# Reworked attention pipeline (more buffers, new order on TensorE and ScalarE), narrower value products, expert tiles of 128 tokens

**Trace summary.** How to read it: one execution, slowest core, us unless ns; L and a number is a source line. 1 busy time by engine, 2 the same in 40 slices (tenths; PEclk the granted TensorE clock), 3 DMA queues, 4 the chain that set the end, 5 groups by cost and what they waited for, 6 DMA issues and landing times.

```text
span 1549.8 us, 20493 instructions
## 1 busy us (share of the span) xinstructions
PE 1389.5 (90%) x6864; PEld 1100.8 (71%) x6864; DVE 855.7 (55%) x1704; ACT 504.8 (33%) x1143; POOL 622.3 (40%) x392
## 2 busy tenths in 40 slices
PE   6898889998869999999689999989969993999899
PEld 3666666666657667666478888888857752999887
DVE  8988988889556766763787777534100003222310
ACT  3444444444313334332343443332211111211222
POOL 5654655556234444442664554422430003121133
PEclk9766766667557999999889999997989995999999
DMA  6000000000007455450310100120159945111000
GB/s 261 27 1 26 26 26 10 16 26 26 26 28 265 145 200 182 143 202 7 118 42 28 53 28 15 31 80 15 48 193 317 323 143 184 41 41 41 0 27 34
DMA packets 72056, 133.42 MB, mean 86 GB/s; under 512 B 4183, under 2 KB 28887, under 8 KB 71712
## 3 DMA queue, kind: packets, MB, share of 16 engines
q1 hardware_dynamic: 66864, 114.33, 21.7%
q0 software_dynamic: 3200, 14.67, 2.5%
q10 hardware_dynamic: 1904, 3.34, 0.6%
HBM read 114.32 MB, written 20.65 MB: 87 GB/s over the span
## 4 chain that ended last, share of the span: by engine, by line
PE 74%; issue 10%; DVE 5%; POOL 5%; DMA 2%; ACT 2%; DVEq 0%; ACTq 0%; SPq 0%; POOLq 0%
PE psS L957 13%; PE psS L941 10%; PE pC L1025 8%; PE psT L949 5%; PE pB L1015 4%; PE pA L1015 4%; DVE m L731 2%; DVE wk L740 2%; PE pA L1077 2%; PE pA L1078 2%; PE pC L986 2%; POOL sc L390 2%; PE pA L1079 2%; PE pA L1063 2%; PE pA L1065 2%
## 5 line engine op out<-in xcount | busy, mean ns | idle before, releaser
L390 POOL TENSOR_SCALAR sc<-sc,m 128x576 f32<-128x576 f32 x144 | 249.0, 1729 | 378.7 <-DVE m L731 370.3
L731 DVE MAX8 m<-wk 128x8 f32<-128x576 f32 x432 | 310.2, 745 | 0.7
L957 PEld LDWEIGHTS psS<-vb,pT 128*128 128x128 f32 (+1 forms) x1440 | 230.5, 232 | 98.4 <-PE psS L941 41.6
L957 PE MATMUL psS<-vb,pT 128*128 128x130 f32 (+1 forms) x1440 | 281.4, 343 | 7.1 <-ACT pT L492 3.4
L941 PE MATMUL psS<-qk 64*128 64x288 f32 (+1 forms) x576 | 226.1, 524 | 21.0 <-ACT sc L480 12.2
L740 DVE MATCH_REPLACE8 wk<-m,wk 128x576 f32<-128x576 f32 x288 | 213.8, 742 | 0.0
L392 POOL TENSOR_TENSOR ex<-sc,ex 128x576 f32<-128x576 f32 x144 | 202.8, 1408 | 12.0
L731 DVE MAX8 m<-sc 128x8 f32<-128x576 f32 x144 | 108.8, 756 | 153.4 <-ACT sc L480 149.3
L941 PEld LDWEIGHTS psS<-qk 64*128 64x128 f32 (+1 forms) x576 | 119.8, 230 | 87.4 <-ACT sc L480 32.5
L949 PE MATMUL psT<-cs,ex 128*128 128x128 f32 x576 | 117.0, 337 | 63.5 <-POOL ex L392 63.1
L501 ACT ACTIVATE xu<-psS 128x65 f32<-128x65 f32 (+1 forms) x128 | 28.8, 225 | 396.9 <-PE psS L957 396.9
(11 more groups left out here) (145 smaller groups left out, 2260.0 us busy)
## 6 DMA issues: line engine op xcount, KB each, us to landing
w1b<-in_w SPq DMA_DIRECT2D x13, 2048.0 KB, 8.2
w2b<-in_w SPq DMA_DIRECT2D x13, 2048.0 KB, 9.4
w1c<-in_w SPq DMA_DIRECT2D x4, 2048.0 KB, 8.6
w2c<-in_w SPq DMA_DIRECT2D x4, 2048.0 KB, 9.9
wr<-in_wg SPq DMA_DIRECT2D x24, 256.0 KB, 3.1
wr<-in_wv SPq DMA_DIRECT2D x24, 256.0 KB, 3.3
wor<-in_wo SPq DMA_DIRECT2D x6, 1024.0 KB, 9.8
qk<-in_qx SPq DMA_DIRECT2D x16, 352.0 KB, 3.4
```

The source lines that it names most:

```text
L390: nc.gpsimd.tensor_scalar(sc[p % 3][:, :], sc[p % 3][:, :], m8[p % 3][:, TOPK - 1:TOPK], None, ALU.is_ge).then_inc(mask_ready, 1)
L731: nc.vector.max(m8[p % 3][:, 8 * r:8 * r + 8], (wk[p % 2] if r else sc[p % 3])[:, :]).then_inc(done, 1)
L957: last = nc.tensor.matmul(psO[:, 0:2 * D + 2], pT[par][0:k, c, :], vb[hh][0:k, c, :, :].rearrange("p b d -> p (b d)"), start=c == 0, stop= ...
```

**Timings so far.**

| what | value |
| --- | --- |
| median of 3 runs | 1546.07 us (1535.36 to 1555.13) |
| profiled execution, span | 1549.8 us |
| TensorE matmul busy | 1389.5 us (90%) |
| VectorE busy | 855.7 us (55%) |
| GpSimd busy | 622.3 us (40%) |
| ScalarE busy | 504.8 us (33%) |

**Reference program.**

```python
# attention: B, H, S, D = 4, 8, 576, 64; top_k = 32
scores = scale * np.matmul(q, k.transpose(0, 1, 3, 2))
kth = np.partition(scores, -top_k, axis=-1)[..., -top_k:-top_k + 1]
scores = np.where(scores >= kth, scores, -1e9)
attn = softmax(scores);  x = attn @ v              # -> tokens 2304 x 512
# experts: 8 of them, w1 (512 x 1024), w2 (1024 x 512)
do_compute = (x @ w_skip) > 0
e_idx = np.argmax(xc @ w_gate, axis=1)             # xc = x[do_compute]
y[mask] = gate_w[mask, None] * (np.maximum(xc[mask] @ w1[e], 0) @ w2[e])
x[do_compute] = xc + y
# gated layer: w_gate, w_val (512 x 1536), w_out (1536 x 512)
out = (silu(x @ w_gate) * (x @ w_val)) @ w_out
```

**Modification.** The scores get 6 buffers, the exponents 3. In a window TensorE makes the scores first and then turns the probabilities, and it no longer waits for the scores before the value product; ScalarE takes the exponent before it copies the turned probabilities, and copies a tile's output one window later. The turned probabilities lie in two neighbouring PSUM banks and are copied by one instruction, with the exponents' tail padded by zeros that GpSimd writes at the start; the value product lies in the second of these banks. It takes only the values of the tile's own sequence (65 columns), and for the mixed tile two products of 64 queries, each in one column half of the array. Expert tiles hold 128 tokens in place of 96, at most 16 of them in place of 20. Some buffers are shared to make room (`r_sm`, `us`, `yg`). The first body is taken out of the hardware loop.

```diff
 WP = 3
 WC = FC // WP
-XS = 96
+XS = 128
 XT = TOK // XS
-MT = XT + NE
+MT = (TOK + NE * (XS - 1)) // XS
 SLOTS = MT * XS
 TB = 3
 NB = TOK // TB
 QW = S + P
+SB = 6
 NEG = -3.0e38
 SCALE = float(D) ** -0.5
...
         qk = [sb(f"qk{i}", [P, QW + S]) for i in range(2)]
         vb = [sb(f"vb{i}", [P, KC, 2, D + 1]) for i in range(2)]
-        sc = [sb(f"sc{i}", [P, S]) for i in range(3)]
-        ex = [sb(f"ex{i}", [P, S]) for i in range(2)]
+        sc = [sb(f"sc{i}", [P, S]) for i in range(SB)]
+        ex = [sb(f"ex{i}", [P, KC * P]) for i in range(3)]
         wk = [sb(f"wk{i}", [P, S]) for i in range(2)]
-        m8 = [sb(f"m8{i}", [P, TOPK]) for i in range(3)]
+        m8 = [sb(f"m8{i}", [P, TOPK]) for i in range(SB)]
         ngm = [sb(f"ngm{i}", [P, 1]) for i in range(2)]
         pT = [sb(f"pT{i}", [P, KC, P]) for i in range(2)]
...
         psS = ctx.enter_context(nc.psum_tensor("psS", [P, 2, 512], F32))
-        psT = ctx.enter_context(nc.psum_tensor("psT", [P, 512], F32))
-        psU = ctx.enter_context(nc.psum_tensor("psU", [P, 512], F32))
-        psO = psS[:, 1, 512 - 2 * (D + 1):512]
+        psTU = ctx.enter_context(nc.psum_tensor("psTU", [P, 2, 512], F32))
+        psT = psTU[:, 0, :]
+        psTf = psTU[:, :, :].rearrange("p b f -> p (b f)")
+        psO = psTU[:, 1, 256:256 + 2 * (D + 1)]
         pA = ctx.enter_context(nc.psum_tensor("pA", [P, 512], F32))
         pB = ctx.enter_context(nc.psum_tensor("pB", [P, 512], F32))
...
             pool.dma_start(ys[SLOTS:SLOTS + 1, :], zeros[0:1, 0, :]).then_inc(scratch_zeroed, 16)
+            for i in range(3):
+                nc.gpsimd.memset(ex[i][:, S:KC * P], 0.0).then_inc(pads_zeroed, 1)
+
             def mask(n, p):
...
                 pool.wait_ge(kth_ready, n + 1)
                 settled(pool, pool_seat)
-                nc.gpsimd.tensor_scalar(sc[p % 3][:, :], sc[p % 3][:, :], m8[p % 3][:, TOPK - 1:TOPK], None, ALU.is_ge).then_inc(mask_ready, 1)
+                nc.gpsimd.tensor_scalar(sc[p % SB][:, :], sc[p % SB][:, :], m8[p % SB][:, TOPK - 1:TOPK], None, ALU.is_ge).then_inc(mask_ready, 1)
                 pool.wait_ge(mask_ready, n + 1)
-                nc.gpsimd.tensor_tensor(ex[p % 2][:, :], sc[p % 3][:, :], ex[p % 2][:, :], ALU.mult).then_inc(probs_ready, 1)
+                nc.gpsimd.tensor_tensor(ex[p % 3][:, 0:S], sc[p % SB][:, :], ex[p % 3][:, 0:S], ALU.mult).then_inc(probs_ready, 1)
             def scatter(q):
...
             def copy_scores(n, p):
                 act.wait_ge(scores_ready, n + 1)
-                wait(act, probs_ready, n - 2)
-                nc.scalar.activation(sc[p % 3][:, :].rearrange("p (a b) -> p a b", a=2), psS[:, :, 0:S // 2], ACT.Copy).then_inc(scores_copied, 1)
+                wait(act, probs_ready, n - SB + 1)
+                nc.scalar.activation(sc[p % SB][:, :].rearrange("p (a b) -> p a b", a=2), psS[:, :, 0:S // 2], ACT.Copy).then_inc(scores_copied, 1)
             def exponent(n, p):
                 act.wait_ge(rowmax_ready, n + 1)
-                nc.scalar.mul(ngm[p % 2][:, :], m8[p % 3][:, 0:1], -SCALE).then_inc(negmax_ready, 1)
-                wait(act, probsT_ready, n - 1)
+                nc.scalar.mul(ngm[p % 2][:, :], m8[p % SB][:, 0:1], -SCALE).then_inc(negmax_ready, 1)
+                wait(act, probsT_ready, n - 2)
                 act.wait_ge(negmax_ready, n + 1)
-                nc.scalar.activation(ex[p % 2][:, :], sc[p % 3][:, :], ACT.Exp, bias=ngm[p % 2][:, :], scale=SCALE).then_inc(exp_ready, 1)
+                nc.scalar.activation(ex[p % 3][:, 0:S], sc[p % SB][:, :], ACT.Exp, bias=ngm[p % 2][:, :], scale=SCALE).then_inc(exp_ready, 1)
             def copy_probsT(n, p):
                 act.wait_ge(probsT_ready, n + 1)
-                nc.scalar.activation(pT[p % 2][:, 0:KC - 1, :], psT[:, :].rearrange("p (c q) -> p c q", q=P), ACT.Copy)
-                nc.scalar.activation(pT[p % 2][0:KL, KC - 1, :], psU[0:KL, 0:P], ACT.Copy).then_inc(probsT_copied, 1)
+                nc.scalar.activation(pT[p % 2][:, :, :].rearrange("p c q -> p (c q)"), psTf[:, 0:KC * P], ACT.Copy).then_inc(probsT_copied, 1)
             def copy_out(n, h, t):
...
                     nc.scalar.activation(xu[:, t, ds(h, 1), :], psO[:, o:o + D + 1].unsqueeze(1), ACT.Copy).then_inc(out_copied, 1)
-            def body(b, h0, last, fill):
+            def body(b, h0, first, last, fill):
                 for p in WINDOWS:
                     if not (last and p + 1 >= BODY):
                         copy_scores(b + (p + 1), p + 1)
-                    copy_probsT(b + (p - 2), p - 2)
                     if not (last and p >= BODY):
                         exponent(b + p, p)
-                    copy_out(b + (p - 2), h0 + (p - 2) // NT, (p - 2) % NT)
+                    if not (first and p == 2):
+                        copy_out(b + (p - 3), h0 + (p - 3) // NT, (p - 3) % NT)
+                    copy_probsT(b + (p - 2), p - 2)
                     fill(p - 2)
+                if last:
+                    copy_out(b + (BODY - 1), h0 + 1, NT - 1)
             def router_tiles(q, ts):
...
             copy_scores(2, 2)
             exponent(1, 1)
-            with act.Fori(0, ITS - 1) as it:
-                body(it * BODY, it * 2, False, lambda w: None)
-            body((ITS - 1) * BODY, (ITS - 1) * 2, True, lambda w: None)
+            body(0, 0, True, False, lambda w: None)
+            with act.Fori(1, ITS - 1) as it:
+                body(it * BODY, it * 2, False, False, lambda w: None)
+            body((ITS - 1) * BODY, (ITS - 1) * 2, False, True, lambda w: None)
...
                 settled(dve, dve_seat)
                 done = rowmax_ready if r == 0 else kth_ready if r == 3 else dve_pass[p % 2]
-                nc.vector.max(m8[p % 3][:, 8 * r:8 * r + 8], (wk[p % 2] if r else sc[p % 3])[:, :]).then_inc(done, 1)
+                nc.vector.max(m8[p % SB][:, 8 * r:8 * r + 8], (wk[p % 2] if r else sc[p % SB])[:, :]).then_inc(done, 1)
             def remove(n, n2, p, r):
...
             def turn_probs(n, p):
-                par = p % 2
                 pe.wait_ge(probs_ready, n + 1)
-                for c in range(KC - 1):
-                    nc.tensor.transpose(psT[:, c * P:(c + 1) * P], ex[par][:, c * P:(c + 1) * P], ident)
-                nc.tensor.transpose(psU[0:KL, 0:P], ex[par][:, (KC - 1) * P:S], ident).then_inc(probsT_ready, 1)
+                for c in range(KC):
+                    if c == KC - 1:
+                        wait(pe, out_copied, n)
+                    last = nc.tensor.transpose(psTf[:, c * P:(c + 1) * P], ex[p % 3][:, c * P:(c + 1) * P], ident)
+                last.then_inc(probsT_ready, 1)
             def attend(n, p):
                 hh, t, par = (p % BODY) // NT, p % NT, p % 2
                 pe.wait_ge(probsT_copied, n + 1)
+                o = int(t > MID)
                 for c in range(KC):
-                    k = P if c < KC - 1 else KL
-                    last = nc.tensor.matmul(psO[:, 0:2 * D + 2], pT[par][0:k, c, :], vb[hh][0:k, c, :, :].rearrange("p b d -> p (b d)"), start=c == 0, stop=c == KC - 1)
+                    if t == MID:
+                        for g in range(2):
+                            last = nc.tensor.matmul(psO[64 * g:64 * g + 64, g * (D + 1):(g + 1) * (D + 1)], pT[par][:, c, 64 * g:64 * g + 64],
+                                                    vb[hh][:, c, g, :], start=c == 0, stop=c == KC - 1)
+                    else:
+                        last = nc.tensor.matmul(psO[:, o * (D + 1):(o + 1) * (D + 1)], pT[par][:, c, :], vb[hh][:, c, o, :], start=c == 0, stop=c == KC - 1)
                 last.then_inc(out_ready, 1)
...
                 for p in WINDOWS:
                     x = p + 2
+                    if not (last and x >= BODY):
+                        scores(b + x, x, loads + 48 * (x // BODY + 1) if x % NT == 0 else None)
                     turn_probs(b + (p - 2), p - 2)
                     fill(p - 2)
-                    if not (last and x >= BODY):
-                        scores(b + x, x, loads + 48 * (x // BODY + 1) if x % NT == 0 else None)
-                    if x % NT > MID and not (last and x >= BODY):
-                        pe.wait_ge(scores_ready, b + (x + 1))
                     attend(b + (p - 2), p - 2)
...
             pe.wait_ge(const_ok, 2)
+            pe.wait_ge(pads_zeroed, 3)
             scores(0, 0, 48)
             scores(1, 1)
             scores(2, 2)
             scores(3, 3)
-            with pe.Fori(0, ITS - 1) as it:
+            body(0, 0, False, lambda w: None)
+            with pe.Fori(1, ITS - 1) as it:
                 body(it * BODY, it * 48, False, lambda w: None)
             body((ITS - 1) * BODY, (ITS - 1) * 48, True, lambda w: None)
```

More of the change, by code:

```diff
@@ L123, in build @@
         r_sl = sb("r_sl", [P, NT, NE])
-        r_sm = sb("r_sm", [P, NT, NE])
         r_st = sb("r_st", [P, NT])
@@ L150, in build @@
                 wl = [sb(f"wl{i}", [P, 2, DC, P], F32R, r2) for i in range(2)]
```

(21 more changed lines are left out.)

**Predicted.** VectorE and TensorE share the bound in the lone attention, TensorE limits beside experts and gated layer. Terms: 1546 - 25 - 28 - 10 + 15 - 20 + 5 = 1483, put at 1495 us for overlap, range 1450 to 1540.

**After the run.** The kernel now needs 0.87% more time.

The changed kernel takes 1559.58 us, the median of 18 runs (1553.6 to 1564.77), against 1546.74 us before (1535.36 to 1559.27, 18 runs): a ratio of 1.0087 with a 95% interval of 1.0067 to 1.0108. It is slower by a little under one per cent. Its profiled execution has a span of 1557.5 us. Every trace shows one execution.

The account below looks back on a forecast made before the run.

Parts of the forecast that it names:

- the first stage gets faster by 25 us: Lone attention, 0 to 400 us: deeper buffers and the earlier exponent give back half of VectorE's 46 idle us, 25 off.
- The rival named: Lone attention: TensorE idles during the copy, keeps the low clock, 72 windows grow about 1 us, near 1560; no own chance.
- The value product saves 0.4 us a window: Second stage's 72 windows: 65 columns for 130 cut the value product from 1.58 to 1.2 us, 28 us off.
- Expert tiles of 128 add 15 us beside the attention and 5 in half 1: Experts: wider tiles slow the hidden products, 15 us more beside attention, and add only about 5 us in half 1.
- The late expert goes, 20 us off: Between windows: one late expert starved VectorE 26.6 us; it goes if no expert exceeds 128 tokens, 20 us off.
- Expert and gated work covers the copy, 10 us off: Second stage: expert or gated work on TensorE covers ScalarE's copy between turning and value product, some 10 us off.

**Why the prediction was wrong.**

The forecast was 1495 us (1450 to 1540), faster by over 2% with a chance of 0.66; the kernel took 1559.58 us for 1546.74 before, a ratio of 1.0087 (1.0067 to 1.0108).

**The main cause.** In the lone attention the new order on TensorE (scores, turning, wait for ScalarE's copy, value product) and the value product of 65 columns together hold TensorE at half rate. A tile's four score instructions take 2.29 us at half rate and under 1.3 at full; they were at full rate in about 30 of 67 places before and in 4 of 64 after. That stage ends at 472.6 us in place of 411.1, and the 61 us lost there are more than the 51 won beside the experts and the gated layer. To get the time back, either part put back is enough: with the probabilities turned first the kernel took 1479.58 us, with 130 columns in the new order 1482.28, with both 1469.27. With 130 columns for the plain tiles alone it took 1481.22, with 130 for the mixed tile alone 1559.72, so the plain tiles' product is the partner.

The two remedies work in different ways. With 130 columns the idle copy stays, a window at half rate is even longer (6.80 us for 6.66), and the full rate is back in about 36 of 65 places. With the probabilities turned first the idle copy is gone, a window at half rate takes 5.61 us, and the full rate is there in only about 19 of 66. At 1.05 us for each of the 71 windows the shorter window is worth, as an estimate, 75 of the 90 us by which that stage shrinks (472.6 to 382.2 us), the rest being windows at full rate.

**The step that failed: the first stage gets faster by 25 us.** The prediction took VectorE's idle time there (46 of 400 us) as something that deeper buffers would give back, and left TensorE's rate as it was. It had the row for the danger, TensorE busy 348.3 of 400 us at a granted clock of 0.72: windows alternated between 4.82 us at VectorE's pace and 6.24 to 6.36 at half rate. The durations show this; the printed clock alone does not, for it was wrong for 160 us in the kernel after. What the stage takes is the mixture. The change did shorten TensorE's instructions a little, but 8 of 71 windows were under 5.2 us after it, and 32 before. The rest of the change (deeper buffers, ScalarE's order, its single copy, the wait for the scores that is dropped) does what was forecast and more: with the probabilities turned first and 130 columns, as before the change, the stage ends at 375.9 us, 35 less than before. Which of these parts gives the 35 us was not run.

**The rival named was half right.** The prediction's way to the other side said that the idle copy would keep the clock low, add about 1 us to each lone window and end near 1560 us. The mean window grew from 5.39 to 6.21 us, and the time is that. That the time fell on its number is in part luck, as it blamed the copy alone. With the same 0.79 us of idle time in each window and 130 columns, the kernel took 1482.28 us. The chances put 0.08 on slower by over 2% and 0.26 on within 2%, where it ended, though the low clock already stood in the profile of before.

**The value product saves 0.4 us a window.** It went from 1.58 us to 1.23 us beside the experts, about as estimated from the 1.39 us of weight loads. But little of this is due to the columns: with 130 of them in the rest of the changed kernel it takes 1.28 us at the same place, and 1.39 for 1.33 in the lone windows. With the probabilities turned first as well it takes 1.39 us beside the experts, so the new order gives 0.11 us, and the remaining 0.19 us, from 1.58, comes from the rest of the change; which part (the last of its five pieces of keys is now 128 deep in place of 64, and the product lies in another PSUM bank) was not separated. The narrowing itself, taken by the prediction as the source of 28 us, is worth 0.05 us a window, and even that does not show in the time: from the first reciprocal to the second it was 588.6 us with 65 columns and 582.1 with 130. This term was mis-sized: it is nil or a small loss.

**Expert tiles of 128 add 15 us beside the attention and 5 in half 1.** These terms were mis-sized: the first is nil and the second about 1. 32 hidden products take 3.74 us with 128 columns and took 3.78 with 96 (first pair of lines below, kernel after). In half 1 an expert's tile follows the other after 14.45 us, for 14.32 before, which is 1 us for eight of them.

```profile
741.61 3.74 PE L1027 MATMUL pB<-xTe,w1b 128*128 128x128 f32 x32
745.18 1.23 PE L971 MATMUL psTU<-vb,pT 128*128 128x65 f32 x10
```

```profile
646.15 3.74 PE L1022 MATMUL pA<-xTe,w1b 128*128 128x128 f32 x32
649.72 1.28 PE L966 MATMUL psTU<-vb,pT 128*128 128x130 f32 x10
```

The second pair is from the kernel with 130 columns in the new order.

**The late expert goes, 20 us off.** This fits: between 500 and 990 us the longest distance between two exponents was 31.5 us and is 13.7, and expert tiles of 128 alone in the kernel before shorten the second part by 19 us in the profiled executions, the whole from a median of 1547.3 to 1530.53 (ratio 0.9711 to 0.9937).

**Expert and gated work covers the copy, 10 us off.** The size holds: the new order is worth 9 us in the second part (588.6 us with it, 597.6 without) and 13 with 130 columns (582.1 and 594.8). That the covered copy gives them is not shown, since the value product itself is also 0.10 us shorter there in the new order (1.23 for 1.33).

What stays open is what the rate follows: why the idle copy and the plain tiles' 65 columns together, and neither alone, keep it at half for nearly the whole stage. The runs show which kernels have it and which do not, in this loop, and not a rule for others.

**What to carry to other kernels.**

Where a stage's windows come in two lengths, its time is a mixture of TensorE's two rates, and a change there has to be judged by the mixture first: taking columns out of a product whose duration hardly changes (1.39 to 1.33 us) can cost 77 us, and letting TensorE idle for a copy can cost 80, if the other is there as well. Try such changes singly and in pairs, for each of these cost 10 to 13 us alone by the medians and 90 together. An order that pays where other work fills TensorE (9 us here) need not be used where nothing does; a kernel with the two orders, each in its stage, was not run.

**What the runs showed of the hardware.**

- In this loop TensorE's rate depended on a product's width at almost the same busy time: at half rate 2.40 us with 65 columns and 2.53 with 130, each behind the same 0.79 us of idle time, yet 8 windows of 71 under 5.2 us with the one and 42 with the other.
- The granted clock in the profile can be wrong for 160 us on end: 1.00 from 40 to 200 us in the changed kernel, with score instructions at 2.29 us, the duration that they have at half rate elsewhere.
- For products with float32 weights of 128x128, 96 or 128 columns make no difference (3.78 and 3.74 us for 32), and 65 or 130 next to none.
- Two products of 64 queries in the two column halves of the array, 20 instructions in all, take 0.80 us at full rate, less than the 1.33 us of ten products of 128 queries with the same 65 columns.
